# Scores of the second quarter's attention tiles computed in the first quarter and parked in DRAM

**Profile.** One profiled execution on the slowest core, in us unless ns is written; L12 is line 12 of the kernel. 1 busy time (PEld: TensorE's weight loads), 2 busy tenths in 40 slices (PEclk: granted clock), 3 DMA queues, 4 the chain that ended last, 5 costly groups with the idle time before them and its releaser, 6 DMA issues.

```text
span 1245.2 us, 25164 instructions
## 1 busy us (share of the span) xinstructions
PE 1208.7 (97%) x8475; PEld 1072.1 (86%) x8475; DVE 779.9 (63%) x2314; ACT 540.9 (43%) x1289; POOL 626.5 (50%) x579
## 2 busy tenths in 40 slices
PE   6999999999999999999999999999999999999998
PEld 5777787888878898898998998998998998998997
DVE  5888989889898446876653553553553553553553
ACT  4776867777677444322322322422412412412420
POOL 4998757667676438616416416426326326326310
PEclk9999999999999999999999999999999999999999
DMA  4774747645455471112012012011011012022002
GB/s 135 256 272 146 285 160 241 218 117 213 175 188 209 185 289 56 36 46 69 17 52 68 11 57 67 7 60 67 3 64 67 1 66 67 0 67 67 0 0 76
DMA packets 72942, 130.25 MB, mean 105 GB/s; under 512 B 42016, under 2 KB 42016, under 8 KB 63648
## 3 DMA queue, kind: packets, MB, share of 16 engines
q1 hardware_dynamic: 72864, 129.27, 29.9%
HBM read 110.12 MB, written 19.14 MB: 104 GB/s over the span
## 4 chain that ended last, share of the span: by engine, by line
PE 78%; POOL 8%; DVE 6%; issue 5%; ACT 3%; DMA 0%; SPq 0%; ACTq 0%; DVEq 0%; POOLq 0%
PE banks L485 24%; PE banks L487 23%; PE banks L486 23%; POOL probs L1393 2%; PE banks L521 2%; PE banks L554 2%; PE banks L530 1%; POOL lower L1406 1%; POOL lower L1400 1%; POOL g_lo L1351 1%; POOL wd_lo L1356 1%; DVE upper_left L1034 1%; PE banks L547 1%; POOL wu_lo L1356 1%; ACT probs L790 1%
## 5 line engine op out<-in xcount | busy, mean ns | idle before, releaser
L1366 POOL TENSOR_TENSOR w_lo<-wu_raw,w_hi 128x512 fp32r<-128x512 f32 x64 | 83.2, 1311 | 383.0 <-ACT w_hi L885 383.0
L485 PE MATMUL banks<-xo_lo,w_hi 128*128 128x288 f32 x896 | 266.1, 297 | 2.3 <-DVE parts_f L1194 2.2
L486 PE MATMUL banks<-xo_hi,w_lo 128*128 128x288 f32 x896 | 264.4, 295 | 0.0
L487 PE MATMUL banks<-xo_hi,w_hi 128*128 128x288 f32 x896 | 263.5, 294 | 0.0
L1275 DVE SCALAR_TENSOR_TENSOR x<-banks,plan_e,x 128x512 f32<-128x512 f32 x126 | 94.6, 751 | 239.2 <-PE banks L487 237.9
L485 PE MATMUL banks<-wd_lo,h_hi 128*128 128x512 f32 x576 | 224.8, 390 | 0.0
L487 PE MATMUL banks<-wd_hi,h_hi 128*128 128x512 f32 x576 | 224.5, 390 | 0.0
L486 PE MATMUL banks<-wd_hi,h_lo 128*128 128x512 f32 x576 | 224.4, 390 | 0.0
L1194 DVE TENSOR_TENSOR parts_f<-banks,parts_f 128x288 f32<-128x288 f32 x320 | 145.2, 455 | 72.4 <-PE banks L487 70.0
L952 ACT ACTIVATE h_hi<-parts_f 128x288 fp32r<-128x288 f32 x192 | 84.9, 445 | 237.6 <-DVE parts_f L1194 237.4
L485 PEld LDWEIGHTS banks<-xo_lo,w_hi 128*128 128x128 f32 x896 | 167.9, 187 | 5.0 <-DVE parts_f L1194 2.7
(11 more groups left out here) (128 smaller groups left out, 2453.9 us busy)
## 6 DMA issues: line engine op xcount, KB each, us to landing
wu_raw<-in_moe_w_dram SPq DMA_DIRECT2D x32, 512.0 KB, 4.4
wd_raw<-in_moe_w_dram SPq DMA_DIRECT2D x32, 512.0 KB, 4.0
wu_hi<-kept_up_hi SPq DMA_DIRECT2D x14, 1024.0 KB, 5.5
wu_lo<-kept_up_lo SPq DMA_DIRECT2D x14, 1024.0 KB, 8.9
wd_hi<-kept_down_hi SPq DMA_DIRECT2D x14, 1024.0 KB, 6.3
wd_lo<-kept_down_lo SPq DMA_DIRECT2D x14, 1024.0 KB, 8.6
q_nat<-in_q_dram SPq DMA_DIRECT2D x64, 72.0 KB, 2.2
wu_raw<-in_moe_w_in_dram SPq DMA_DIRECT2D x8, 512.0 KB, 4.9
```

The source lines that it names most:

```text
L485: pe.matmul(to, a_hi, b_lo, start=first, stop=False, skip_group_check=added)
L486: pe.matmul(to, a_lo, b_hi, start=False, stop=False, skip_group_check=added)
L487: return pe.matmul(to, a_hi, b_hi, start=False, stop=last, skip_group_check=added)
L1366: pool.tensor_tensor(w1_lo[:, i], w1_operand(i), w1_hi[:, i].bitcast(F32), ALU.subtract).then_inc(lo_split["up"], 1)
```

**Starting point.**

| | us |
|---|---|
| median of 3 runs | 1248.19 (1247.68 to 1250.55) |
| the profiled execution | 1247.27 |
| its span in the trace | 1245.2 |

**Reference program.**

```python
def _attn_ref(q, k, v):                       # 2 batches, 8 heads, 576 keys, 64
    scores = (1 / sqrt(D)) * q @ k.T
    kth = np.partition(scores, -32, axis=-1)[..., -32:-31]
    scores = np.where(scores >= kth, scores, -1e9)
    attn = exp(scores - max) / sum
    return attn @ v

def _moe_ref(x, w_in, w_out):                 # 1152 x 512, 512 x 2048, 2048 x 512
    h = x @ w_in
    return (h * sigmoid(h)) @ w_out

def _moe2_ref(x, w_gate, w1, w2):             # 8 experts, 512 x 1024 and 1024 x 512
    P = exp(x @ w_gate - max)
    for _ in range(8):
        P /= P.sum(1, keepdims=True) + 1e-9
        P /= P.sum(0, keepdims=True) + 1e-9
        P *= N / E
    return sum(P[:, e:e+1] * (np.maximum(x @ w1[e], 0) @ w2[e]) for e in range(E))
```

**Change tried.** In each of the first 18 steps TensorE also makes the scores of the same tile of the second quarter (same keys, the other queries), into the two PSUM banks that the dummy products used; the dummy products of a step go from 10 to 4. ScalarE copies those scores to one of five buffers (`copy_parked`), VectorE takes their maximum (`fold_parked`), and a DMA stores both to DRAM, 442 KB for a full tile. In the second quarter a DMA brings them back, three steps before they are used, and TensorE's scores, ScalarE's copy and VectorE's maximum of that quarter are left out. For the first quarter's own tiles, VectorE makes `lower` by a minimum, and GpSimd's two integer operations are left out in that quarter. The order of each engine's work around these places is in the diff, which is cut; the parts left out adapt counts of semaphores and the order of the loads of q.

```diff
--- before.py
+++ after.py
+PARKED = 1
+LOADED = tuple(qr for qr in range(QUARTERS) if qr != PARKED)
+PSLOTS = 5
...
+def is_parked(tile):
+
+    return tile // NT == PARKED
+
+
+def own(tile):
+
+    return tile if tile < PARKED * NT else max(PARKED * NT, tile - NT)
+
+
+def store_slot(p):
+
+    return p % PSLOTS
+
+
+def load_slot(p):
+
+    return (p + NT) % PSLOTS
+
+
+def stores_in(slot, upto=NT):
+
+    return 16 * len(range(slot, upto, PSLOTS))
...
+        before_g = ExitStack()
+        parked_qT = sb("parked_qT", [P, H, QT], F32, before_g)
+        parked_q = sb("parked_q", [QROWS, 2, QC, 2, D], F32, before_g)
+        before_g.close()
...
+        parked = sb("parked", [P, PSLOTS, S + KHALF], F32, early)
...
+        def scores_at(tile):
+
+            return parked[:, load_slot(tile - PARKED * NT), 0:S] if is_parked(tile) else scores[:, tile % 3, :]
+
+        def upper_at(tile):
+
+            return parked[:, load_slot(tile - PARKED * NT), S:S + KHALF] if is_parked(tile) else upper[:, tile % 2, :]
+
+        def wait_parked(eng, tile):
+
+            p = tile - PARKED * NT
+            eng.wait_ge(park_loaded[load_slot(p)], 16 * (p // PSLOTS + 1))
...
+            def store_parked(p):
+
+                sp.wait_ge(park_folded, p + 1)
+                sp.dma_start(park[p], parked[:, store_slot(p), :]).then_inc(park_stored[store_slot(p)], 16)
+
+            def load_parked(p):
+
+                sp.wait_ge(park_stored[store_slot(p)], stores_in(store_slot(p), p + 1))
+                if p < PSLOTS:
+                    sp.wait_ge(park_stored[load_slot(p)], stores_in(load_slot(p)))
+                else:
+                    sp.wait_ge(lowered, PARKED * NT + p - PSLOTS + 1)
+                sp.dma_start(parked[:, load_slot(p), :], park[p]).then_inc(park_loaded[load_slot(p)], 16)
...
+                if 0 <= step - 2 < NT:
+                    store_parked(step - 2)
+                if 0 <= step - 15 < NT:
+                    load_parked(step - 15)
...
+            def park_scores(p):
+                h, r = TILES[p]
+                if r == 0:
+                    pe.wait_ge(parked_q_ready, h + 1)
+                if r == REST_TILE:
+                    for j in range(GROUP):
+                        for c in range(2):
+                            last = pe.matmul(ps_m[REST * j:REST * (j + 1), c, 0:KHALF],
+                                             parked_qT[D * c:D * (c + 1), GROUP * h + j, 2 * P:QT],
+                                             k_half(GROUP * h + j, c), start=True, stop=True)
+                else:
+                    for c in range(2):
+                        last = pe.matmul(ps_m[:, c, 0:KHALF], parked_qT[D * c:D * (c + 1), h, P * r:P * (r + 1)],
+                                         k_half(h, c), start=True, stop=True)
+                last.then_inc(park_done, 1)
...
-                if step < NT + FIRST_SLICE:
+                if NT <= step < NT + FIRST_SLICE:
+                    if step == NT:
+                        pe.wait_ge(park_copied, NT)
                     keep_clock(ps_m[:, 1, 0:P], 4)
-                if step + 1 < ALL:
+                if step + 1 < ALL and not is_parked(step + 1):
                     scores_of(step + 1)
                 if 0 <= step - 3 < ALL:
                     weigh_values(step - 3)
                 if 0 <= step - 3 < ALL:
                     spread_sums(step - 3)
                 silu_slice(slice_at(step, 1))
-                if step < NT + FIRST_SLICE:
+                if step == 0:
+                    transpose_parked_head(0)
+                if step < NT:
+                    need(pe, park_copied, step)
+                    need(pe, park_folded, step)
+                    if step == 0:
+                        pe.wait_ge(parked_q_ready, 1)
+                    transpose_parked_head(parked_head_at(step + 1))
+                    keep_clock(ps_m[:, 1, 0:P], 4)
+                    park_scores(step)
+                elif step < NT + FIRST_SLICE:
                     keep_clock(ps_m[:, 1, 0:P], 6)
...
+            def copy_parked_head(h):
+                if h is None:
+                    return
+                act.wait_ge(parked_heads_t, h + 1)
+                act.copy(parked_qT[:, h, 0:2 * QROWS], ps_m[:, 0, KHALF:KHALF + 2 * QROWS])
+                act.copy(parked_qT[:, h, 2 * QROWS:QT], ps_m[:, 1, KHALF:KHALF + QROWS]).then_inc(parked_q_ready, 1)
+
+            def copy_parked(p):
+                act.wait_ge(park_done, p + 1)
+                copy_parked_head(parked_head_at(p + 1))
+                if p >= PSLOTS:
+                    act.wait_ge(park_stored[store_slot(p)], stores_in(store_slot(p), p))
+                act.copy(parked[:, store_slot(p), 0:S].rearrange("p (c n) -> p c n", c=2),
+                         ps_m[:, :, 0:KHALF]).then_inc(park_copied, 1)
...
                     copy_output(step - 3)
                 if 0 <= step - 2 < ALL:
                     guard_sum(step - 2)
+                if step == 0:
+                    copy_parked_head(0)
                 if step < ALL + 22:
                     split_pieces(pieces_at(step, 0))
                 if 0 <= step - 1 < ALL:
                     penalise(step - 1)
+                if step < NT:
+                    copy_parked(step)
                 if step < ALL + 22:
                     split_pieces(pieces_at(step, 1))
                 take_slice(slice_at(step, 1))
...
+            def fold_parked(p):
+
+                dve.wait_ge(park_copied, p + 1)
+                dve.tensor_tensor(parked[:, store_slot(p), S:S + KHALF], ps_m[:, 0, 0:KHALF],
+                                  parked[:, store_slot(p), KHALF:S], ALU.max).then_inc(park_folded, 1)
+
             def fold(tile):
 
-                dve.wait_ge(s_copied, tile + 1)
+                dve.wait_ge(s_copied, own(tile) + 1)
                 need(dve, lower_ready, tile - 1)
+                if tile < NT:
+                    need(dve, lower_topped, 2 * (tile - 1))
+                    dve.tensor_tensor(lower[:, tile % 2, :], ps_s[:, 0, 0:KHALF], scores[:, tile % 3, KHALF:S],
+                                      ALU.min).then_inc(lower_ready, 1)
                 dve.tensor_tensor(upper[:, tile % 2, :], ps_s[:, 0, 0:KHALF], scores[:, tile % 3, KHALF:S],
                                   ALU.max).then_inc(folded, 1)
...
                 new, old = step < ALL, 0 <= step - 1 < ALL
                 if old:
                     search(step - 1, 2)
+                if 0 <= step - 1 < NT:
+                    fold_parked(step - 1)
                 if new:
                     search(step, 0)
                 take_slice(slice_at(step - 1, 1))
...
                     remove(step, 1)
                 if old:
                     merge(step - 1)
-                if step + 1 < ALL:
+                if step + 1 < ALL and not is_parked(step + 1):
                     fold(step + 1)
                 if old:
                     least_kept(step - 1)
...
             for step in STEPS:
                 if 0 <= step - 2 < ALL:
                     lower_scores(step - 2)
-                if step < ALL:
+                if NT <= step < ALL:
                     sum_pairs(step)
                     take_upper(step)
                 if step <= ALL:
```

More of the change, by code:

```diff
@@ L203, in units_by @@
     return unit_of(tile) + (unit_ending(tile) is not None) if tile >= 0 else 0
+def is_parked(tile):
[8 more added lines that the diff above has]
+    return 16 * len(range(slot, upto, PSLOTS))
 def heads_by(tile):
-    return H * (tile // NT) + sum(r == 0 for _, r in TILES[0:tile % NT + 1]) if tile < ALL else H * QUARTERS
+    if tile >= ALL:
+        return H * len(LOADED)
+    before = H * sum(qr < tile // NT for qr in LOADED)
+    return before if is_parked(tile) else before + sum(r == 0 for _, r in TILES[0:tile % NT + 1])
 def units_of_group(qr, g):
@@ L216, in head_at, with parked_head_at @@
 def head_at(tile):
-    if tile < ALL and TILES[tile % NT][1] == 0:
-        return H * (tile // NT) + TILES[tile % NT][0]
-    return None
+    if tile < ALL and TILES[tile % NT][1] == 0 and not is_parked(tile):
+        return H * LOADED.index(tile // NT) + TILES[tile % NT][0]
+    return None
+def parked_head_at(step):
+    return TILES[step][0] if 0 <= step < NT and TILES[step][1] == 0 else None
 def loads_of(hh):
-    return sum(6 if i // H % 2 == 0 else 2 for i in range(hh % 2, hh + 1, 2))
+    return sum(6 if LOADED[i // H] % 2 == 0 else 2 for i in range(hh % 2, hh + 1, 2))
 def need(eng, sem, count):
@@ L270, in build @@
         k_nat = sb("k_nat", [KROWS, 2, QC, 2, D], F32, early)
-        q_nat = sb("q_nat", [QROWS, QC, 2, D], F32, early)
+        q_nat = [sb("q_nat_0", [QROWS, QC, 2, D], F32, early)]
         v_nat = sb("v_nat", [P, H, KC, D], F32, early)
@@ L284, in build @@
         lower = sb("lower", [P, 2, KHALF], F32, early)
+        q_nat.append(sb("q_nat_1", [QROWS, QC, 2, D], F32, early))
```

(119 more changed lines are left out.)

**Estimate beforehand.** The prediction took a new VectorE-ScalarE ring to bound the first quarter and TensorE the second before the change. A loss of 18.5 us less a gain of 11.5 made it 7 us slower, about 1255 us, range 1240 to 1264.

**Effect.** Slower: a run takes 2.5% more time than it did.

| | before | after |
|---|---|---|
| median, us | 1248.14 (1247.68 to 1250.55) | 1280.41 (1273.43 to 1286.03) |
| profiled execution, us | 1247.27 | 1286.03 |
| span, us | 1245.2 | 1284.0 |

The changed kernel is slower by 32.3 us, a ratio of 1.0252 with a 95% interval of 1.0196 to 1.0307. Its spread of 12.6 us is wide beside the 2.9 us of the kernel before, and it goes with TensorE's granted clock: the four executions took 1273.4, 1278.0, 1282.8 and 1286.0 us at a mean clock of 0.981, 0.978, 0.970 and 0.969. The profiled execution is the slowest of them.

A forecast was written before the change was run, and what follows sets the result against it.

The forecast's parts named there:

- the ring: First quarter: waits from VectorE through ScalarE's penalty and parked copy back to VectorE set a step of about 6.5 us.
- 18.5 us had been put down for 17: First quarter: some 17 steps lose 1.1 us each against 5.47 us, about 18.5 us in all.
- TensorE's clock: With fewer dummy products TensorE could also lose its clock and become slower still; no size was given.
- 11.5 us gained in the second quarter: Second quarter: TensorE saves 0.69 us of scores per tile over 18 tiles, up to 12.4 us, counted as 11.5.
- the stores to DRAM: First quarter: the stores of parked scores have five buffers and stay off the path.

**Why the prediction was wrong in size and right on the ring.**

The main cause of the slowdown is where VectorE takes the maximum of the parked scores. In every step of the first quarter VectorE ends its search, ScalarE makes the penalty and then the copy of the parked scores (0.78 and 0.62 us), and VectorE needs that copy behind only one MAX8. VectorE stood idle 16.7 of 60 us for it. With nothing changed but the place of that maximum, 1.6 us of VectorE's work later, the kernel took 1255.9 us in place of 1280.4, against 1248.1 before the change. On top of the ring the idle TensorE ran at a lower clock, and TensorE's products lie in the same loop in steps with new heads. The two causes hang together: the later maximum alone, with the same four dummy products, also brought the clock of 40 to 100 us from 0.74 back to 0.97, so its 24.5 us are ring and clock in one.

Step by step:

- The forecast said that a new ring, VectorE to ScalarE to VectorE, would set the first quarter's step at 6.5 us plus 0.1 to 0.2 us, against 5.47. Right. With the clock held by five more dummy products placed in TensorE's waits, the steps were 6.23 to 6.76 us but for the last of 5.71, 6.42 on average (102.8 us over 16 steps). That is 0.96 us more a step than before, 15.3 us over 16; 18.5 us had been put down for 17.
- The forecast added TensorE's clock in one sentence ("could also lose its clock") and left it out of the sum. This is the step that failed, and the largest term that the sum lacked. The clock was 0.74 from 40 to 100 us. TensorE had been busy 55.12 of these 60 us before; with 4 dummies in place of 10 and with the waits of the ring it had less to do and waited up to 3.7 us at a time. With the five dummies, which brought that clock to 1.00, the kernel took 1269.6 us, 10.8 us less by the medians; in the profiled executions, 1284.0 and 1266.8 us of span, it was 17.2, of which 15.4 fell between tile 0 and tile 16. That kernel still lies above the 1264 us at which the forecast's range ends; the second quarter and the ends of the stage, below, are the rest.
- The low clock cost that much because TensorE was not off the path. The forecast's ring leaves TensorE out; at full clock that is nearly right, since the four dummies ahead of the parked scores could be taken away, with two more put into TensorE's wait, and the steps changed by 0.1 us or less. At the low clock the products between the copy of qT and the parked scores took 6.91 us in place of 3.84, and the two steps around them 16.65 us in place of 13.06.
- The forecast counted 11.5 us gained in the second quarter, from 18 tiles without 0.69 us of scores on TensorE. Measured were 3.6 us, and 4.3 with the five dummies in the first quarter. The term was mis-sized, though the forecast named the reason ("since VectorE is nearly as full") and took off only 0.9 us for it: in the step of 5.35 us from 150.39 us, before the change, TensorE was busy 5.35 and VectorE 5.30 us. Without its scores TensorE is busy 4.52 us of a step, VectorE 5.04, and the step takes 5.12. The low clock took a part here too: it was 0.96 from tile 17 to 35 after the change and 1.00 before. In one step of 7.33 us, where the kernel before took 5.36, TensorE was busy throughout at a clock of 0.77; another, at 0.94, took 6.21 us in place of 5.35. Without the 2.8 us of these two the gain would be about 6.4 us, by our estimate, still not 11.5. The first row is the kernel before, the other two are the kernel after (start:end, length, busy time of PE, PEld, DVE, ACT and POOL, the clock, the DMA share and GB/s):

```profile
150.39:155.74 5.35, 5.35 (x51) 4.29 (x50) 5.30 (x23) 4.79 (x13) 4.56 (x5) 1.00 0.13 31
```

```profile
186.41:191.53 5.12, 4.52 (x43) 3.85 (x44) 5.04 (x21) 3.92 (x11) 3.97 (x5) 1.00 0.54 192
...
197.41:204.74 7.33, 7.33 (x56) 6.64 (x55) 4.08 (x17) 3.49 (x9) 2.98 (x3) 0.77 0.73 296
```

- Left out of the sum were the ends of the stage. The first tile came 5.1 us later: two parked heads are transposed and copied and four dummies run before the first parked scores, which TensorE starts at 18.5 us, and VectorE waited 4.17 us for their copy in the middle of the first search. The passage to the second quarter took 3.8 us more, 2.5 with the five dummies. After the last attention tile 2.8 us more went by, and that is the clock: TensorE was busy 826.17 us there after the change and 823.41 before, with 4989 products in both. With sixteen dummies more a step the same stretch took 831.0 us, as before the change, so parking by itself does not lengthen it.
- Sum of the profiled execution: 5.1 + 30.7 + 3.8 - 3.6 + 2.8 = 38.8 us, the difference of the spans. Of the 30.7 us, 15.3 remain with the five dummies and are put down to the ring; the other 15.4 are put down to the clock.
- The forecast kept the stores to DRAM off the path, and that held: between 30 and 120 us no wait of 1.5 us or more was for a DMA.
- Not in the forecast: making the smaller halves on VectorE in place of GpSimd, without parking, gave 1242.95 us, 6.0 us faster than before. It is the only kernel tried that was faster than the one before.

The Trainium skill, in "TensorE: Matmul & The Clock Gate", section "HAM oscillation — how this bites in real kernels", tells of a kernel in which waits between bursts of products sent the clock down again in each round. The trace here agrees, though its waits are for ScalarE's copies and not for a DMA: over 5 us stretches from 60 us on the clock was 0.58, 1.00, 0.60, 0.50 and 0.87.

Open: how much the later maximum would give with the clock held and TensorE not overfilled. With the later maximum and eight dummies more a step the kernel took 1263.4 us, with TensorE filled to 59.98 of 60 us.

**What to carry to other kernels.**

When work is moved into a stage that has spare engine time, write down for each new handover what stands between producer and consumer on both engines, in program order: here a consumer placed one MAX8 behind the end of the search turned into about 1 us of wait in every step, while the same operation 1.6 us later cost 24.5 us less in all. Then price work that is taken off one engine by what the next fullest engine of that stage still needs, not by the time that the relieved engine saves: TensorE was spared 0.69 us a tile, and a step without a fallen clock went from 5.35 to 5.12 us. And where waits open on TensorE, count its clock in the sum, and look whether its work lies in the loop that waits.

**What the runs showed of the hardware that was not expected.**

The granted clock fell to 0.74 on average from 40 to 100 us, though TensorE was busy 47.95 of these 60 us. Three neighbouring stretches of the kernel after (PE busy is the third figure, the granted clock the third from the end):

```profile
65.00:70.00 5.00, 3.84 (x41) 2.53 (x39) 4.84 (x19) 3.38 (x9) 1.66 (x2) 1.00 0.39 150
70.00:75.00 5.00, 2.39 (x16) 1.64 (x18) 4.01 (x18) 4.03 (x8) 3.86 (x3) 0.60 0.63 117
75.00:80.00 5.00, 5.00 (x43) 3.46 (x41) 2.06 (x10) 2.12 (x7) 1.77 (x2) 0.50 1.03 423
```

Behind a wait of 3.7 us on TensorE that ends at 72.6 us the products ran at half rate (0.50, the lower of the two levels of 1.2 and 2.4 GHz) although TensorE was then busy without a break. In the second quarter the level fell after a shorter wait: TensorE waited 1.99 us until 196.56 us, and the clock was still 1.00 up to 197 us, 0.66 in the next 1 us and 0.50 behind that. A filled wait costs little: 5 dummy products a step, about 1.2 us of TensorE's time in waits, moved the clock of 40 to 100 us from 0.74 to 1.00.

Much the same wait does not always bring the clock down. In every kernel here TensorE waits 1.6 us for VectorE some 84 us behind the last tile's `lower_scores`. These are 10 us around it, before the change and after:

```profile
494.22:504.22 10.00, 8.31 (x61) 7.74 (x60) 8.77 (x17) 3.15 (x9) 2.11 (x2) 1.00 0.20 53
```

```profile
530.18:540.18 10.00, 8.30 (x50) 7.82 (x49) 8.20 (x13) 4.69 (x11) 3.28 (x2) 0.83 0.28 93
```

TensorE was as busy in both, 8.31 and 8.30 us, and the clock was 1.00 in the one and 0.83 in the other. So two executions of nearly equal work can differ by some us through the clock alone; what decides it is not shown.
